# One transpose of the maxima, a masked multiply on VectorE and on-chip transfers for two half copies, in an attention and mixture-of-experts kernel

## The chip, the core and the metric

The kernel runs on one core of a Trainium2 chip. What is measured is the device time of one execution in microseconds (us), as the median of several runs. The core has TensorE (matmuls and transposes, results in PSUM), VectorE, ScalarE, GpSimd, and SyncE, which here only issues DMA transfers. The engines run in parallel and wait for each other by semaphores, all written by hand in this kernel.

## The reference

For 4 x 12 heads of 448 tokens and 64 channels, attention with normed q and k; then a dense two-layer network, then a mixture of 8 experts with one chosen per token. The change touches attention alone.

```python
def _attn_ref(q, k, v, g_q, g_k):           # 4, 12, 448, 64
    def rmsnorm(x, g):
        rms = np.sqrt(np.mean(x * x, axis=-1, keepdims=True) + 1e-06)
        return x / rms * g
    q_n, k_n = (rmsnorm(q, g_q), rmsnorm(k, g_k))
    scores = (1.0 / np.sqrt(64)) * np.matmul(q_n, k_n.transpose(0, 1, 3, 2))
    scores = scores - np.max(scores, axis=-1, keepdims=True)
    attn = np.exp(scores)
    attn = attn / (np.sum(attn, axis=-1, keepdims=True) + 1e-09)
    return np.matmul(attn, v)
# then: r = relu(x @ w_in); g = r * r; x = g @ w_out          (1792 x 768, 2048 wide)
# then: argmax of x @ w_gate picks one of 8 experts per token; relu network of 1024,
#       scaled by its softmax weight and by a sigmoid gate
```

## The kernel before, in words

Attention handles one head per step, for 48 heads. A head's 448 tokens are four groups (TB = 4) of QP = 112. All products are made from a high part in the fast 32-bit format (F32R) and the rest: `q_hh` holds q's high part twice (partitions 0 to 63 and 64 to 127), `k_hl` k's high part (0 to 63) and low part (64 to 127), `k_oh` ones above k's high part, and `q_ml` the negated row maxima in its first row and q's low part in partitions 64 to 127. One product of `k_oh` with `q_ml` and one of `k_hl` with `q_hh` thus give the scores with the maximum already subtracted.

The work of a head is spread over seven steps, and each engine has its own `step(u, m)`, in which the order of the work is written out. In step m:

- TensorE takes the scores of head m (`score_half`, L1077 and L1078), transposes the maxima of head m+1 (`turn_maxima`, L1064: four transposes of a column of 112 into one row of the PSUM bank `turn`), the first half of the rough scores of m+2 (`rough_half`, L1052), probabilities times v of m-1 (`weigh_block`, L1092), between which stand the transposes of the normed q and k of head m+3 into `turn` (`turn_head`, L1041) and the second rough half.
- ScalarE: read_head (L589), exponentials (L556) in two halves with `set_shift` (L563, writes the negated maxima) between, then `high_q` (L570), `high_k` (L576), `high_q_again` (L581, the second copy of q's high part), and the squares of head m+5 (L549).
- VectorE: in four of six steps a reciprocal for a finished pair of heads (`invert`, L801, phases 1 to 4 of `finishing`), the maxima of the rough scores (`max_half`, L778) in two halves with `low_q` (L785) and `low_k` (L791) between, `copy_k` (L795, k's high part into `k_hl`), and the sums of squares of head m+5 (L767, L771).
- GpSimd: normalize (L452), the root (L443), and in two of six steps the scaling of a pair (L458, L460, L465).
- SyncE: loads of q and k of head m+6 (L345, L346; they wait for `normed`), of v of head m+1 (L353; it waits for `weighed`, the end of TensorE's step), and in eight steps a fill of a DRAM buffer (L338).

`turn` is one PSUM bank for both kinds of transposes: `turn_head` waits until the shift of head m+1 has been read out of it (`shift_set`), and `turn_maxima` until head m+2's low k has. Steps -5 to 11 are written out, then a hardware loop of five passes of six steps, then the rest; pairs are finished from step 12 on, in phases counted from a pass's first step, 0. After attention come the dense layer (from L1120) and the experts, which the change leaves alone.

Of the kernel before, what the change touches and what calls it, by code (L numbers as in the profile page):

```python
# [5 lines left out]
F32 = mybir.dt.float32  # L6
# [3 lines left out]
ALU = mybir.AluOpType  # L10
ACT = mybir.ActivationFunctionType
# [3 lines left out]
P = 128  # L15


def attention_moe_kernel(nc, q, k, v, g_q, g_k, w_in, w_out, w_gate, w_output_gate, w1, w2, out):
    B, H, S, D = q.shape
    HEADS = B * H  # L20
    QP, TB = 112, 4
# [25 lines left out]
    with ctx:  # L47
# [3 lines left out]
        def sem(name):  # L51
            return ctx.enter_context(nc.semaphore(name))
# [4 lines left out]
        ident = sb("ident", [P, P])  # L57
# [8 lines left out]

        ident_set = sem("ident_set")
        const_set = sem("const_set")
        ones_set = sem("ones_set")
        gains_loaded = sem("gains_loaded")  # L70
        gains_set = sem("gains_set")
# [8 lines left out]
        q_high = sem("q_high")  # L80
        q_low = sem("q_low")
        k_high = sem("k_high")
        k_low = sem("k_low")
        rough = sem("rough")
        row_max = sem("row_max")
        max_turned = sem("max_turned")
        shift_set = sem("shift_set")
        q_copied = sem("q_copied")
        k_copied = sem("k_copied")
        scored = sem("scored")  # L90
        exped = sem("exped")
        weighed = sem("weighed")
# [50 lines left out]
        def asb(name, shape, dt=F32):  # L143
            return att.enter_context(nc.sbuf_tensor(name, shape, dt))
# [10 lines left out]
        ssq = [asb(f"ssq{r}", [QP, 2, TB]) for r in range(2)]  # L155
        msq = [asb(f"msq{r}", [QP, 2, TB]) for r in range(2)]
        rrms = [asb(f"rrms{r}", [QP, 2, TB]) for r in range(2)]


        q_hh = [asb(f"q_hh{r}", [P, S], F32R) for r in range(3)]  # L160
        k_hl = [asb(f"k_hl{r}", [P, S], F32R) for r in range(3)]
        q_ml = [asb(f"q_ml{r}", [P, S], F32R) for r in range(3)]
# [94 lines left out]
        turn = banks[:, 0, 0:S]  # L257
# [27 lines left out]
        def there(u, m):  # L285

            return not isinstance(u, int) or 0 <= m < HEADS
# [14 lines left out]
        def behind(u, m, n):  # L302

            return not isinstance(u, int) or m >= n
# [9 lines left out]
        def _(sp):  # L314
# [8 lines left out]
            def load(u, m):  # L323

                if there(u, m + 6) and not (isinstance(u, int) and m == FIRST):
                    load_qk(u, m + 6)
                if there(u, m + 1):
                    load_v(u, m + 1)

                if isinstance(u, int) and 0 <= m - (HEADS - 6) < RAW:  # L330
                    c = m - (HEADS - 6)
                    load_chunk(*dense_chunk(c), c)

                if isinstance(u, int) and 4 <= m < 4 + E:
                    e = m - 4
                    if e == 0:
                        sp.wait_ge(fill_set, 2)
                    sp.dma_start(sorted_rows[e * N:e * N + BT].rearrange("(j p) c -> p j c", p=P),  # L338
                                 empty_row[:].unsqueeze(1).broadcast_to([P, 2, ROW])).then_inc(filled, 16)

            def load_qk(u, m):
                i, r = 6 * u + m, m % 3
                if behind(u, m, 3):
                    sp.wait_ge(normed, i - 2)
                sp.dma_start(qk_raw[r][:, 0], q_rows[ds(i, 1)].rearrange("a p t d -> (a p) t d")).then_inc(qk_loaded[r], 16)  # L345
                sp.dma_start(qk_raw[r][:, 1], k_rows[ds(i, 1)].rearrange("a p t d -> (a p) t d")).then_inc(qk_loaded[r], 16)  # L346
# [78 lines left out]
        def _(pool):  # L425
# [2 lines left out]
            pool.affine_select(out=ident[:], in_=ident[:], compare_op=ALU.not_equal, fill=1.0, base=0,  # L428
                               pattern=[[-1, P]], channel_multiplier=1).then_inc(ident_set, 1)
            pool.memset(neg_half[:], -0.5).then_inc(ident_set, 1)  # L430
            for r in range(2):
                pool.memset(v_ones[r][:, :, half(r)[1]], 1.0).then_inc(ones_set, 1)
            pool.memset(ones_c[:], 1.0).then_inc(tri_set, 1)
# [109 lines left out]
        def _(act):  # L543
# [11 lines left out]
                    act.wait_ge(weighed, i - 2)  # L555
                act.activation(prob[r][:, 2 * c:2 * c + 2], score[:, 2 * c:2 * c + 2], ACT.Exp).then_inc(exped, 1)  # L556

            def set_shift(u, m):
                i, r = 6 * u + m, m % 3
                act.wait_ge(max_turned, i + 1)  # L560
                if isinstance(u, int) and m == 0:
                    act.wait_ge(const_set, 6)
                act.activation(q_ml[r][0:1], turn[0:1], ACT.Copy, scale=-1.0).then_inc(shift_set, 1)  # L563

            def high_q(u, m):
                i, r = 6 * u + m, m % 3
                act.wait_ge(turned, i + 1)
# [4 lines left out]
            def high_k(u, m):  # L572
# [1 line left out]
                if isinstance(u, int) and m == 0:  # L574
                    act.wait_ge(const_set, 6)
                act.copy(k_oh[r][D:P], turn[D:P]).then_inc(k_high, 1)  # L576

            def high_q_again(u, m):
                i, r = 6 * u + m, m % 3
                act.wait_ge(q_high, i + 1)  # L580
                act.copy(q_hh[r][D:P], q_hh[r][0:D].bitcast(F32)).then_inc(q_copied, 1)  # L581

            def read_head(u, m):
                i = 6 * u + m
# [19 lines left out]
            def step(u, m):  # L604
                if filling(u, m):
                    square(u, m + 5)
                if there(u, m - 2):
                    read_head(u, m - 2)
                if there(u, m):
                    exp_half(u, m, 0)  # L610
                if there(u, m + 1):
                    set_shift(u, m + 1)
                if there(u, m):
                    exp_half(u, m, 1)
                if there(u, m + 3):
                    high_q(u, m + 3)
                    high_k(u, m + 3)
                    high_q_again(u, m + 3)
                if there(u, m + 5) and not filling(u, m):
                    square(u, m + 5)  # L620
                n, phase = finishing(u, m)
                if phase == 0:
                    set_sums(n, 1)
                if phase == 5:
                    pair_high(n)
                    if not isinstance(n, int):
                        set_sums(n + 1, 0)
                if isinstance(u, int) and m == 11:
                    set_sums(0, 0)
# [122 lines left out]
        def _(dve):  # L752
# [11 lines left out]
            def sums_of_squares(u, m):  # L764
# [5 lines left out]
                    dve.wait_ge(inv_rms, i - 1)  # L770
                dve.tensor_scalar(msq[r][:], ssq[r][:], 1.0 / D, EPS_RMS, ALU.mult, ALU.add).then_inc(mean_sq, 1)  # L771

            def max_half(u, m, c):
                i, r = 6 * u + m, m % 3
                dve.wait_ge(rough, 2 * i + c + 1)
                if c == 0 and behind(u, m, 3):
                    dve.wait_ge(max_turned, i - 2)
                dve.tensor_reduce(maxima[r][:, 2 * c:2 * c + 2], banks[0:QP, 1:3, 0:S], AX_X, ALU.max).then_inc(row_max, 1)  # L778
# [11 lines left out]
                dve.wait_ge(k_high, i + 1)  # L790
                dve.tensor_tensor(k_hl[r][D:P], turn[D:P], k_oh[r][D:P].bitcast(F32), ALU.subtract).then_inc(k_low, 1)  # L791

            def copy_k(u, m):
                r = m % 3
                dve.tensor_copy(k_hl[r][0:D], k_oh[r][D:P].bitcast(F32)).then_inc(k_copied, 1)  # L795

            def invert(n, part):
                cols = slice(part * QP, part * QP + QP)
                if part == 0:
                    dve.wait_ge(sums_set, 2 * n + 2)  # L800
                dve.reciprocal(sums[:, cols], sums[:, cols]).then_inc(sums_inverted, 1)  # L801

            def step(u, m):
                if filling(u, m):
                    sums_of_squares(u, m + 5)
                n, phase = finishing(u, m)
                if n is not None and 1 <= phase <= TB:
                    invert(n, phase - 1)
                if there(u, m + 2):
                    max_half(u, m + 2, 0)  # L810
                if there(u, m + 3):
                    low_q(u, m + 3)
                    low_k(u, m + 3)
                if there(u, m + 2):
                    max_half(u, m + 2, 1)
                if there(u, m + 3):
                    copy_k(u, m + 3)
                if there(u, m + 5) and not filling(u, m):
                    sums_of_squares(u, m + 5)
                if m == FIRST + 1:  # L820
                    set_gain()
# [210 lines left out]
        def _(pe):  # L1032
# [11 lines left out]
            def rough_half(u, m, c):  # L1044
                i, r = 6 * u + m, m % 3
                if c == 0:
                    pe.wait_ge(q_copied, i + 1)
                    pe.wait_ge(k_copied, i + 1)
                if c == 1 or behind(u, m, 1):
                    pe.wait_ge(row_max, 2 * i + c)  # L1050
                for t in range(2 * c, 2 * c + 2):
                    mm = pe.matmul(rough_bank[t % 2], q_hh[r][:, t * QP:(t + 1) * QP], k_hl[r][:], start=True, stop=True)  # L1052
                mm.then_inc(rough, 1)

            def turn_maxima(u, m):

                i, r = 6 * u + m, m % 3
                pe.wait_ge(row_max, 2 * i + 2)
                if there(u, m + 1):
                    pe.wait_ge(k_low, i + 2)  # L1060
                elif isinstance(u, int):
                    pe.wait_ge(k_low, HEADS)
                for t in range(TB):
                    mm = pe.transpose(turn[0:1, t * QP:(t + 1) * QP], maxima[r][:, t:t + 1], ident[0:QP, 0:QP])  # L1064
                mm.then_inc(max_turned, 1)

            def score_half(u, m, c):
                i, r = 6 * u + m, m % 3
# [222 lines left out]
```

## Time and profile before

| | us |
|---|---|
| median of 3 runs | 1221.12 |
| lowest and highest | 1220.99, 1222.73 |
| the profiled execution | 1220.9 |
| its span, first to last instruction | 1218.9 |
| TensorE busy, share of the span | 96% |
| mean granted TensorE clock, share of full | 0.987 |

The profile is of one execution. Attention takes about the first 320 us of its span, the dense layer reaches to about 830, the experts the rest. A name such as L1064 is line 1064 of the kernel. PE is TensorE's matmuls, PEld its weight loads, DVE VectorE, ACT ScalarE, POOL GpSimd, SP (SPq) SyncE. The time of an operation runs from its start to its end; matmuls are pipelined, so that their times overlap. The chain of waits follows the work that ended last back to what released it, and its pieces don't overlap.

### The profile page before, as it was taken

To read this page: it belongs to the slowest core of one execution; us is meant where nothing else is said; L and a number is where in the kernel's file an instruction comes from. 1 tells how busy PE (TensorE), PEld (TensorE's weight loads), DVE (VectorE), ACT (ScalarE), POOL (GpSimd) and SP (SyncE) were. 2 spreads that over 40 slices of the span, in tenths; PEclk is the share of its full clock that TensorE was granted. 3 is DMA by queue.
4 is the path that set the end of the run, shared out by engine and by line. 5 is a ranking of instruction groups with operands and counts; after the bars stand their busy time and mean duration, and the time that the engine had idled before them with its cause. 6 is when DMAs were issued, how large, how long until landed. Compare 5 with 4: busy or idle time off the path is not lost.

```text
span 1218.9 us, 19540 instructions
## 1 busy us (share of the span) xinstructions
PE 1170.1 (96%) x6502; PEld 1027.6 (84%) x6502; DVE 653.2 (54%) x978; ACT 651.5 (53%) x1047; POOL 524.0 (43%) x380
## 2 busy tenths in 40 slices
PE   5999999999999999999999999994999999999997
PEld 3666666666799999999999999994999999999997
DVE  6778888887355446454645442324443444334443
ACT  4888888888544435544444433332544455444544
POOL 5444554454245424453444412231455444454443
PEclk9999999999999999999999999995999999999999
DMA  2253222212333323324233423333566656676654
GB/s 69 72 187 111 56 56 56 56 51 81 111 107 105 110 98 105 104 85 168 77 103 103 160 93 104 104 124 98 192 224 232 214 175 214 207 232 232 216 195 168
DMA packets 181885, 160.22 MB, mean 131 GB/s; under 512 B 31600, under 2 KB 156016, under 8 KB 181840
## 3 DMA queue, kind: packets, MB, share of 16 engines
q1 hardware_dynamic: 178960, 148.01, 38.0%
q0 software_dynamic: 2880, 11.63, 2.5%
q8 instruction: 26, 0.43, 0.1%
q14 instruction: 19, 0.16, 0.0%
HBM read 141.65 MB, written 19.72 MB: 132 GB/s over the span
## 4 chain that ended last, share of the span: by engine, by line
PE 88%; POOL 4%; issue 2%; DVE 2%; ACT 2%; DMA 1%; SPq 0%; POOLq 0%; ACTq 0%; DVEq 0%
PE banks L1092 12%; PE banks L1129 10%; PE banks L1131 10%; PE banks L1130 10%; PE banks L1188 6%; PE banks L1195 6%; PE banks L1192 6%; PE banks L1261 4%; PE banks L1263 4%; PE banks L1262 4%; PE banks L1052 3%; PE banks L1077 3%; PE banks L1078 3%; POOL wout_lo L484 2%; PE banks L1064 2%
## 5 line engine op out<-in xcount | busy, mean ns | idle before, releaser
L484 POOL TENSOR_TENSOR wout_lo<-w_raw,wout_hi 128x768 fp32r<-128x768 f32 x145 | 268.2, 1854 | 445.4 <-ACT wout_hi L643 441.8
L643 ACT CAST wout_hi<-w_raw 128x768 fp32r<-128x768 f32 x146 | 121.7, 834 | 120.6 <-PE banks L1263 77.6
L826 DVE TENSOR_TENSOR win_lo<-w_raw,win_hi 128x768 fp32r<-128x768 f32 x147 | 151.9, 1034 | 30.7 <-ACT win_hi L637 23.6
L1092 PE MATMUL banks<-prob,v_ones 112*128 112x448 f32 x384 | 167.6, 541 | 0.7 <-ACT even_raw L589 0.7
L1188 PE MATMUL banks<-g_hi,wout_lo 128*128 128x448 f32 x384 | 144.0, 375 | 0.3 <-DVE g_lo L835 0.3
L833 DVE TENSOR_TENSOR g_raw<-g_raw 128x448 f32<-128x448 f32 x64 | 54.0, 844 | 166.8 <-ACT g_raw L654 166.7
L1129 PE MATMUL banks<-xhi,win_lo 128*128 128x448 f32 (+1 forms) x384 | 141.1, 367 | 1.1 <-DVE logits L878 1.1
L1195 PE MATMUL banks<-g_hi,wout_hi 128*128 128x448 f32 x384 | 141.9, 369 | 0.0
L1192 PE MATMUL banks<-g_lo,wout_hi 128*128 128x448 f32 x384 | 141.9, 369 | 0.0
L1130 PE MATMUL banks<-xlo,win_hi 128*128 128x448 f32 (+1 forms) x384 | 140.4, 366 | 0.0
L1131 PE MATMUL banks<-xhi,win_hi 128*128 128x448 f32 (+1 forms) x384 | 140.4, 366 | 0.0
L443 POOL TENSOR_TENSOR rrms<-msq,neg_half 112x8 f32<-112x8 f32 x48 | 78.7, 1640 | 138.7 <-DVE msq L771 138.6
L1129 PE MATMUL banks<-xt_hi,win_lo 128*128 128x256 f32 x486 | 136.3, 280 | 1.4 <-DVE xt_lo L1013 1.4
L1131 PE MATMUL banks<-xt_hi,win_hi 128*128 128x256 f32 x486 | 136.7, 281 | 0.0
L1130 PE MATMUL banks<-xt_lo,win_hi 128*128 128x256 f32 x486 | 136.3, 281 | 0.0
L637 ACT CAST win_hi<-w_raw 128x768 fp32r<-128x768 f32 x147 | 121.9, 830 | 0.0
L1261 PE MATMUL banks<-wout_hi,g_lo 128*128 128x384 f32 x320 | 110.8, 346 | 6.3 <-POOL wout_lo L484 6.3
L778 DVE TENSOR_REDUCE maxima<-banks 112x2 f32<-112x896 f32 x96 | 104.8, 1092 | 20.6 <-PE banks L1052 19.1
L1263 PE MATMUL banks<-wout_hi,g_hi 128*128 128x384 f32 x320 | 107.6, 336 | 0.0
L1262 PE MATMUL banks<-wout_lo,g_hi 128*128 128x384 f32 x320 | 107.2, 335 | 0.0
L838 DVE SCALAR_TENSOR_TENSOR g_lo<-banks,g_hi 128x256 fp32r<-128x256 f32 x81 | 34.1, 421 | 112.4 <-ACT g_hi L658 112.4
L1129 PEld LDWEIGHTS banks<-xt_hi,win_lo 128*128 128x128 f32 x486 | 91.7, 189 | 1.8 <-DVE xt_lo L1013 1.8
(146 smaller groups left out, 2365.1 us busy)
## 6 DMA issues: line engine op xcount, KB each, us to landing
w_raw<-in_moe_w_dram SPq DMA_DIRECT2D x168, 384.0 KB, 3.7
w_raw<-in_moe_w_in_dram SPq DMA_DIRECT2D x64, 384.0 KB, 3.9
w_raw<-in_moe_w_out_dram SPq DMA_DIRECT2D x64, 384.0 KB, 4.5
xrow<-sorted_rows SPq DMA_DIRECT2D x11, 772.0 KB, 6.4
sorted_rows<-empty_row SPq DMA_DIRECT2D x8, 772.0 KB, 4.2
qk_raw<-in_q_dram SPq DMA_DIRECT2D x48, 112.0 KB, 2.4
qk_raw<-in_k_dram SPq DMA_DIRECT2D x48, 112.0 KB, 2.2
v_ones<-in_v_dram SPq DMA_DIRECT2D x48, 112.0 KB, 2.5
```

The lines of the kernel that those rows point to most:

```text
L484: pool.tensor_tensor(wout_lo[c % 2][:], w_raw[c % RAW][:, 1], wout_hi[c % 2][:].bitcast(F32), ALU.subtract).then_inc(w_out_low, 1)
L826: dve.tensor_tensor(win_lo[c % 2][:], w_raw[c % RAW][:, 0], win_hi[c % 2][:].bitcast(F32), ALU.subtract).then_inc(w_in_low, 1)
L1092: mm = pe.matmul(weigh, v_ones[r][:, t], prob[m % 3][:, t], start=(t == 0), stop=(t == TB - 1))
L1129: pe.matmul(up_bank[r][:, 0:width], win_lo[r][:, cols], xh(k), start=(k == 0), stop=False)
L1130: pe.matmul(up_bank[r][:, 0:width], win_hi[r][:, cols], xl(k), start=False, stop=False)
L1131: mm = pe.matmul(up_bank[r][:, 0:width], win_hi[r][:, cols], xh(k), start=False, stop=(k == KD - 1))
L1188: pe.matmul(acc, wout_lo[r][:, cols], g_hi[r][:], start=(c == 0), stop=False)
L1192: pe.matmul(acc, wout_hi[r][:, cols], g_lo[r][:], start=False, stop=False)
L1195: mm = pe.matmul(acc, wout_hi[r][:, cols], g_hi[r][:], start=False, stop=(c == C1 - 1))
L1261: pe.matmul(acc, g_lo[r][:, toks], wout_hi[r][:, cols], start=(c == 0), stop=False)
L1262: pe.matmul(acc, g_hi[r][:, toks], wout_lo[r][:, cols], start=False, stop=False)
L1263: mm = pe.matmul(acc, g_hi[r][:, toks], wout_hi[r][:, cols], start=False, stop=(c == C2 - 1))
```

## The change

The maxima of a head are transposed by one transpose (112 x 4 to 4 x 112) instead of four. They lie then in four partitions, and four rows of `q_ml` carry the shift: VectorE multiplies the transposed maxima, read four times over, by a constant that is -1 where row and token group agree and 0 elsewhere (`minus_one_at`, set up at the start on GpSimd). The ones in `k_oh` add the rows up. `set_shift` thus moves from ScalarE, between the exponentials, to VectorE, between the reciprocal and the first half of the maxima. `high_q_again` on ScalarE and `copy_k` on VectorE become two transfers from SBUF to SBUF that SyncE issues in step m for head m+3 (`copy_halves`), between the loads of q and k and that of v; the sums of squares then close VectorE's step directly behind the second maxima. The first rough half waits for the transfers and for `k_low`.

```diff
+        minus_one_at = asb("minus_one_at", [TB, TB, QP])
@@ SyncE, load(u, m)
                     load_qk(u, m + 6)
+                if there(u, m + 3):
+                    copy_halves(u, m + 3)
                 if there(u, m + 1):
                     load_v(u, m + 1)
+            def copy_halves(u, m):
+                i, r = 6 * u + m, m % 3
+                sp.wait_ge(q_high, i + 1)
+                if behind(u, m, 3):
+                    sp.wait_ge(scored, 2 * i - 4)
+                sp.dma_start(q_hh[r][D:P].bitcast(F32), q_hh[r][0:D].bitcast(F32)).then_inc(q_copied[r], 16)
+                sp.wait_ge(k_high, i + 1)
+                sp.dma_start(k_hl[r][0:D].bitcast(F32), k_oh[r][D:P].bitcast(F32)).then_inc(k_copied[r], 16)
@@ GpSimd, at the start
+            pool.memset(minus_one_at[:], 0.0).then_inc(mask_set, 1)
+            pool.wait_ge(mask_set, 1)
+            pool.affine_select(out=minus_one_at[:], in_=minus_one_at[:], compare_op=ALU.not_equal, fill=-1.0, base=0,
+                               pattern=[[-1, TB], [0, QP]], channel_multiplier=1).then_inc(mask_set, 1)
@@ ScalarE
-            def set_shift(u, m):
-                i, r = 6 * u + m, m % 3
-                act.wait_ge(max_turned, i + 1)
...
-                act.activation(q_ml[r][0:1], turn[0:1], ACT.Copy, scale=-1.0).then_inc(shift_set, 1)
-            def high_q_again(u, m):
...
-                act.copy(q_hh[r][D:P], q_hh[r][0:D].bitcast(F32)).then_inc(q_copied, 1)
...
-                if there(u, m + 1):
-                    set_shift(u, m + 1)
...
-                    high_q_again(u, m + 3)
@@ VectorE
+            def set_shift(u, m):
+                i, r = 6 * u + m, m % 3
+                dve.wait_ge(max_turned, i + 1)
...
+                dve.tensor_tensor(q_ml[r][0:TB].rearrange("p (t q) -> p t q", t=TB), turn[0:TB, 0:QP].unsqueeze(1).broadcast_to([TB, TB, QP]),
+                                  minus_one_at[:], ALU.mult).then_inc(shift_set, 1)
-            def copy_k(u, m):
-                r = m % 3
-                dve.tensor_copy(k_hl[r][0:D], k_oh[r][D:P].bitcast(F32)).then_inc(k_copied, 1)
...
                     invert(n, phase - 1)
+                if there(u, m + 1):
+                    set_shift(u, m + 1)
                 if there(u, m + 2):
                     max_half(u, m + 2, 0)
...
                     max_half(u, m + 2, 1)
-                if there(u, m + 3):
-                    copy_k(u, m + 3)
                 if there(u, m + 5) and not filling(u, m):
                     sums_of_squares(u, m + 5)
@@ TensorE, rough_half and turn_maxima
-                    pe.wait_ge(q_copied, i + 1)
-                    pe.wait_ge(k_copied, i + 1)
+                    pe.wait_ge(q_copied[r], 16 * (2 * u + m // 3 + 1))
+                    pe.wait_ge(k_copied[r], 16 * (2 * u + m // 3 + 1))
+                    pe.wait_ge(k_low, i + 1)
-                for t in range(TB):
-                    mm = pe.transpose(turn[0:1, t * QP:(t + 1) * QP], maxima[r][:, t:t + 1], ident[0:QP, 0:QP])
-                mm.then_inc(max_turned, 1)
+                pe.transpose(turn[0:TB, 0:QP], maxima[r][:], ident[0:QP, 0:QP]).then_inc(max_turned, 1)
```

## Rows read from the trace of the kernel before

**Rows 1.** The page's first part: busy us, share of the span, instructions.
```profile
PE 1170.1 (96%) x6502; PEld 1027.6 (84%) x6502; DVE 653.2 (54%) x978; ACT 651.5 (53%) x1047; POOL 524.0 (43%) x380
```
**Rows 2.** Chain of waits, 235 to 260 us: start us, us, what.
```profile
240.60 0.21 PE banks L1077
...
242.22 0.39 PE banks L1064 x4
...
243.77 0.38 PE banks L1041 x4
...
246.83 0.21 PE banks L1077
...
250.00 0.52 PE banks L1041 x4
...
253.19 0.21 PE banks L1077
```
**Rows 3.** Timeline, 249.3 to 253.5 us: start us, us, engine, line, operation.
```profile
249.28 0.52 ACT L563 ACTIVATE q_ml<-banks 1x448 fp32r<-1x448 f32 x1
...
249.91 0.40 PEld L1041 LDWEIGHTS banks<-ident,qk_n 112*128 112x128 f32 x4 [0.64 <-issue]
...
250.62 0.63 ACT L570 ACTIVATE q_hh<-banks,gain 64x448 fp32r<-64x448 f32 x1
...
253.40 0.58 SPq L353 DMA_DIRECT2D v_ones<-in_v_dram  x1
```
**Rows 4.** Timeline of VectorE, 200 to 238 us, a step with a reciprocal.
```profile
226.18 0.68 DVE L785 SCALAR_TENSOR_TENSOR q_ml<-banks,gain,q_hh 64x448 fp32r<-64x448 f32 x1 [0.71 <-ACT q_hh L570]
226.88 0.63 DVE L791 TENSOR_TENSOR k_hl<-banks,k_oh 64x448 fp32r<-64x448 f32 x1
227.54 1.09 DVE L778 TENSOR_REDUCE maxima<-banks 112x2 f32<-112x896 f32 x1
228.55 0.38 DVE L795 CAST k_hl<-k_oh 64x448 fp32r<-64x448 f32 x1
228.96 0.69 DVE L767 TENSOR_REDUCE ssq<-sq 112x8 f32<-112x512 f32 x1
229.68 0.17 DVE L771 TENSOR_SCALAR msq<-ssq 112x8 f32<-112x8 f32 x1
229.76 0.85 DVE L801 RECIPROCAL sums<-sums 128x112 f32<-128x112 f32 x1
230.60 1.09 DVE L778 TENSOR_REDUCE maxima<-banks 112x2 f32<-112x896 f32 x1
```
**Rows 5.** Groups by form, 50 to 300 us: busy us, mean ns of one.
```profile
L1052 PEld LDWEIGHTS banks<-k_hl,q_hh 128*112 128x112 f32 x160 | 25.2, 178 | 15.8 <-issue 8.1 <-DVE maxima L778 7.2
...
L791 DVE TENSOR_TENSOR k_hl<-banks,k_oh 64x448 fp32r<-64x448 f32 x40 | 25.1, 628 | 1.2
...
L563 ACT ACTIVATE q_ml<-banks 1x448 fp32r<-1x448 f32 x40 | 21.2, 530 | 9.5 <-PE banks L1064 9.5
```
**Rows 6.** Timeline of ScalarE, 243.5 to 257 us.
```profile
244.19 0.63 ACT L570 ACTIVATE q_hh<-banks,gain 64x448 fp32r<-64x448 f32 x1 [0.22 <-PE banks L1041]
244.84 0.53 ACT L576 CAST k_oh<-banks 64x448 fp32r<-64x448 f32 x1
```
**Rows 7.** From issue to landing: k's loads (L346), 200 to 280 us, then v's (L353).
```profile
DMA to landing us min/median/max: 2.1/2.2/2.4
...
DMA to landing us min/median/max: 2.3/2.5/2.7
```
**Rows 8.** The page's issues of fills; landing of k's loads behind fills, 56 to 62 us.
```profile
sorted_rows<-empty_row SPq DMA_DIRECT2D x8, 772.0 KB, 4.2
...
DMA to landing us min/median/max: 3.6/3.6/3.7
```
**Rows 9.** Chain of waits at the start, 10 to 30 us.
```profile
17.73 0.91 PE banks L1064 x4
```
**Rows 10.** Timeline of GpSimd at the start.
```profile
4.21 0.46 POOL L437 MEMSET k_oh<- 128x448 f32 x1
```

More of the change, by code:

```diff
@@ L68, in attention_moe_kernel @@
         const_set = sem("const_set")
+        mask_set = sem("mask_set")
         ones_set = sem("ones_set")
@@ L87, in attention_moe_kernel @@
         shift_set = sem("shift_set")
-        q_copied = sem("q_copied")
-        k_copied = sem("k_copied")
+        q_copied = [sem(f"q_copied{r}") for r in range(3)]
+        k_copied = [sem(f"k_copied{r}") for r in range(3)]
         scored = sem("scored")
@@ L556, in exp_half @@
                 act.activation(prob[r][:, 2 * c:2 * c + 2], score[:, 2 * c:2 * c + 2], ACT.Exp).then_inc(exped, 1)
-            def set_shift(u, m):
-                i, r = 6 * u + m, m % 3
-                act.wait_ge(max_turned, i + 1)
-                if isinstance(u, int) and m == 0:
-                    act.wait_ge(const_set, 6)
-                act.activation(q_ml[r][0:1], turn[0:1], ACT.Copy, scale=-1.0).then_inc(shift_set, 1)
             def high_q(u, m):
@@ L576, in high_k @@
                 act.copy(k_oh[r][D:P], turn[D:P]).then_inc(k_high, 1)
-            def high_q_again(u, m):
-                i, r = 6 * u + m, m % 3
-                act.wait_ge(q_high, i + 1)
-                act.copy(q_hh[r][D:P], q_hh[r][0:D].bitcast(F32)).then_inc(q_copied, 1)
             def read_head(u, m):
@@ L771, in sums_of_squares @@
                 dve.tensor_scalar(msq[r][:], ssq[r][:], 1.0 / D, EPS_RMS, ALU.mult, ALU.add).then_inc(mean_sq, 1)
+            def set_shift(u, m):
+                i, r = 6 * u + m, m % 3
+                dve.wait_ge(max_turned, i + 1)
+                if isinstance(u, int) and m == 0:
+                    dve.wait_ge(const_set, 6)
+                    dve.wait_ge(mask_set, 2)
+                dve.tensor_tensor(q_ml[r][0:TB].rearrange("p (t q) -> p t q", t=TB), turn[0:TB, 0:QP].unsqueeze(1).broadcast_to([TB, TB, QP]),
+                                  minus_one_at[:], ALU.mult).then_inc(shift_set, 1)
             def max_half(u, m, c):
```

## The prediction

> **What bounds the kernel now.** I read the busy shares first, then the chain of waits through a few steps of the attention loop, then the timelines of the engines that feed it. TensorE is busy 96% of the span [rows 1]. In the steady loop the chain is TensorE alone: a step (one head) runs from 240.60 to 246.83, 6.23 us, with no piece of another engine [rows 2]. The reader is to see in it the four transposes of maxima, 0.39 us from 242.22, which the change cuts to one, and the four transposes of the next head (L1041), which start 3.17 us into the step and end 0.38 us later. One step in six, from 246.83 to 253.19, is 6.36 us; its L1041 piece takes 0.52 instead of 0.38. There ScalarE wrote the shift at 249.28 to 249.80, the weight load of L1041 followed at 249.91, and the transposes ended 0.14 us late, at 250.52 [rows 2, 3]. So TensorE does wait for the shift once it is late enough. I measure from a step's first score matmul, T. The load was at T+3.08 and cost 0.14, so T+2.94 would have been free, and the signal stands 0.11 ahead of the load: the free deadline for the shift's end is T+2.83, 0.34 us ahead of the transposes' own start. The shares hide what matters next: the order of the work in VectorE's step.
>
> **TensorE's part.** One transpose goes for four: three quarters of 0.39, or 0.292 us a head, all on the path. A transpose of one column of weights and one of 128 take the same (0.39 and 0.38 for four [rows 2]), so one of four columns should too: 0.097. New step: 5.93 us; rough scores of the head after next start at T+1.72, L1041 at T+2.88, its end is T+3.26, the free deadline for the shift is T+2.54. TensorE gains a third wait (k_low), long fulfilled, and its waits now stand behind 0.1 us of work instead of 0.39. No row shows such a place. Bounds: 0 (every wait in the chain above is hidden) and 0.10 a head (the load's 0.11 behind a signal [rows 3]). I take 0 and keep 0.10.
>
> **VectorE's part.** It loses copy_k and gains set_shift between invert and the first maxima reduction. Price of set_shift: 448 columns out of PSUM against SBUF cost 0.628 us on VectorE (L791 in [rows 5]); the same shift cost ScalarE 0.530 (L563 in [rows 5]). I take 0.63; the ends are 0.53 and 0.68 (the scalar_tensor_tensor of rows 4). In a step without a reciprocal VectorE waits for the transpose (T+1.72), starts some 0.05 later and ends at T+2.40, before the deadline. In a step with one it is another matter. The loop is: shift written, L1041, high_q, low_q, low_k, second maxima, sum of squares, mean square, reciprocal, shift. From the rows: shift end to high_q 0.76 (0.11 to the load, 0.61 to the transposes' end [rows 2, 3], 0.04 to ScalarE: 244.15 to 244.19 [rows 2, 6]); high_q to low_q 0.66 (its 0.63 [rows 6] and the gap of 0.03 that its neighbours show); low_q to low_k 0.70, low_k to maxima 0.66; maxima to squares between 1.01 (maxima to copy_k) and 1.12 (a reduction's full 1.09 and a 0.03 gap), taken as 1.10; squares to mean 0.72; mean to reciprocal 0.08; reciprocal to the next instruction 0.84 [rows 4]; set_shift 0.63. The sum is 6.15 us, against TensorE's 5.93. Before, the shift lay on ScalarE and the reciprocal took time that VectorE idled away; now it stands ahead of the shift. Each such step therefore loses 0.22 us. They are the steps in which pairs are finished and squares still summed: phases 1 to 4 of the five passes of the loop, 20 steps, 4.4 us. The first maxima behind set_shift end 1.09 later, ahead of low_q (1.42 after the shift) and just ahead of the second rough half. If no such step lost anything, 4.4 us come back; if set_shift cost 0.68 and the squares came at 1.12, it would be 5.8.
>
> The gap from maxima to squares is where a rule bears. The rows show low_k to maxima at 0.66, its full 0.63 and a gap, but maxima to copy_k at 1.01, short of 1.09 [rows 4]. The Trainium skill (VectorE: DVE Perf Modes, section "Two Vector instructions with no wait between them") says that an instruction whose input starts in another quadrant of partitions than the last read of the same memory starts only once the earlier ones have finished. Both rows agree. By it the squares, which read the low partitions after low_k read the high ones, come at 1.12 and the sum grows by 0.4 us; without it they could come at 1.01, and it shrinks by 1.8 us.
>
> **ScalarE's part.** It loses set_shift and high_q_again, about 1.1 us a step, and adds nothing. It was the late one only in the sixth step, where high_q began at 250.62, straight behind the exponentials [rows 3]. The old 0.14 us there goes, in five steps: 0.7. But pair_high and two set_sums still stand in ScalarE's row there, behind GpSimd's pair; I put high_q 0.1 late, which reaches the shift of the next step: 0.5 given back. It is an estimate; bounds 0 and 0.14.
>
> **The copies.** Two transfers of 112 KB a head on SyncE's queue. high_q starts 0.04 after L1041 ends, at T+3.30; high_k starts 0.65 later and takes 0.53 [rows 6], so its end is T+4.48. SyncE issues v's load 0.21 after its signal (253.19 to 253.40, an issue of 0.58 [rows 2, 3]): the q copy is issued at T+4.14 to T+4.72 at the latest, and the k copy starts there, by T+4.7. No row shows an on-chip transfer. Nearest: the k loads of the same 112 KB, 2.2 us from the start of the issue to landing, 2.1 to 2.4 in steady steps; v loads 2.5, 2.3 to 2.7 [rows 7]; and 3.6 us for a load behind a 772 KB fill, which itself takes 4.2 [rows 8]. I take 2.2, the same size and place in the queue. The copy lands at T+6.9. The rough scores start at T+5.93+1.72=T+7.65 and want the signal 0.34 ahead, at T+7.31. The cover is 0.4 us: a landing of up to 2.6 us costs nothing, above that every tenth costs 4.5 us over 45 heads. A fill (eight steps) is issued behind v's load at the step's start and lands 4.2 us later, about when the copies are issued. Behind the copies SyncE issues v's load, which waits for the end of the step anyway, and then q's and k's, so in the loop the copies hold nothing up.
>
> The Trainium skill (DMA: Bandwidth & Descriptors, section "Anatomy of one DMA") gives about 2.0 us fixed and the bytes at 436 GB/s for a transfer issued by GpSimd; an estimate by it is 2.26 us for 112 KB, and the sum would stay. No run here shows an on-chip one yet.
>
> **The start.** TensorE runs there at half speed: the maxima of the first head take 0.91 us to their end [rows 9]. GpSimd gets a memset and a select more ahead of its other memsets of 0.46 us each, whose last starts at 4.21 [rows 10] and ahead of its first work: about 1 us later. Head 0's rough scores wait for a transfer instead of two copies, some 0.6 us more. Against it two maxima transposes save 0.55 us each at half speed. By the chain redrawn to head 1's maxima I get 0.5 us gained; bounds: 1.5 lost and 1.0 gained.
>
> **The sum**, against the profiled execution: 1220.9 us, of which the span is 1218.9. Heads 2 to 47: 46 x 0.292 = 13.4 gained; start 0.5; old stall 0.7; 20 x 0.22 = 4.4 and 0.5 given back. Net 9.7: 1211.2. The median of the runs shown is 1221.12, 0.2 above that execution, so I predict 1211.4. After attention TensorE is again bound alone, and what is saved before it should stay saved.
>
> **Rivals.**
> (a) Everything is hidden. It takes a loop with the reciprocal of 5.93 or less: shorter gaps than in rows 3 and 4, or TensorE needing no 0.34 us of lead. It gives 1211.4 - 4.4 - 0.5 = 1206.5.
> (b) More is given back: 0.68 for set_shift, 1.12 for the squares (1.4 us) and a bubble at TensorE of up to 0.10 a head (4.8 us), which could eat into the rest. It gives 1213.5 to 1218.
> (c) Slower: the k copy lands late in each step. From a landing of 2.6 us on TensorE waits, at 2.6 + 9.7/45 = 2.82 us nothing is left. With the 3.6 us of the load behind the fill the price is 45 x 1.0 = 45 us: 1256. For it: v's 2.5 to 2.7 [rows 7] stands at the edge. Against it: k's 2.2 is for the same size, and no HBM read is in it.
> (d) It doesn't do what it says: the one transpose takes as long as four, because its 0.1 us doesn't cover the weight load behind it (0.18 us for L1052 by itself [rows 5]). At most 0.08 x 46 = 4 us are lost, 1215.5; it counts under (b).
>
> **How the numbers follow.** Forecast (1209 to 1213.5) 0.5; (a) 0.2; (b) and (d) 0.13; nearly nothing left, by (b) or a little of (c), 0.06; (c) 0.11. Within 0.2%, about what a measurement here can tell from no change, is 1218.7 to 1223.6. So faster 0.83, same 0.06, slower 0.11. The range of 8 in 10 takes in (a) and most of (b): 1205.5 to 1217.
>
> **What would show it.** The chain after: one piece of 0.10 for L1064, step 5.93 in the first twelve heads. In steps with a reciprocal about 6.15, with L1041's piece near 0.6 and its load behind VectorE's set_shift. In the sixth, 6.0. Row for set_shift: 0.63. Landing of k_hl copies: 2.2, and no wait of L1052 for a DMA. Wrong would be: steps of 5.93 everywhere (then the lead or a gap is misread), steps above 5.93 without a reciprocal (a bubble or the shift at its deadline), or L1052 released by a DMA (then the landing, not VectorE, sets the step).

## The result, and the profile after

| | before | after |
|---|---|---|
| median, us | 1221.92 (4 runs) | 1212.35 (4 runs) |
| lowest and highest, us | 1220.99, 1223.2 | 1211.59, 1212.88 |
| the profiled execution, and its span | 1220.9, 1218.9 | 1211.59, 1209.7 |

The ratio is 0.9917, with a 95% interval of 0.9905 to 0.993. The forecast was 1211.4 in a range of 1205.5 to 1217. The changed lines in the profile after: L1073 is the one transpose of the maxima (L1064 before), L1050 `turn_head` (L1041), L1062 the rough scores (L1052), L1085 and L1086 the scores (L1077, L1078), L783 the masked multiply on VectorE, L582 `high_q` (L570), L810 the reciprocal (L801), L791 the maxima (L778), L798 and L804 the low parts, L771 and L775 the squares' sums, L352 and L354 the copies.

The page's first part (against [rows 1]), and the issues of the two kinds of copies with their median us to landing:

```profile
PE 1159.8 (96%) x6358; PEld 1014.6 (84%) x6358; DVE 659.4 (55%) x978; ACT 605.4 (50%) x951; POOL 525.4 (43%) x382
...
q_hh<-q_hh SPq DMA_DIRECT2D x48, 112.0 KB, 2.1
k_hl<-k_oh SPq DMA_DIRECT2D x48, 112.0 KB, 2.3
```

The chain of waits through two steps of a pass, the answer to [rows 2]:

```profile
241.16 0.38 PE banks L1050 x4
...
244.22 0.21 PE banks L1085
...
245.84 0.10 PE banks L1073
...
247.11 0.57 PE banks L1050 x4
...
250.37 0.20 PE banks L1085
...
253.25 0.47 PE banks L1050 x4
...
256.39 0.21 PE banks L1085
```

The maxima take 0.10 us instead of 0.39. Steps without a reciprocal are 5.94 us (6.23 before). The first step with one in a pass, from 244.22, is 6.15, with L1050 at 0.57; the three behind it are 6.02 or 6.03, with L1050 at 0.45 to 0.47. This holds from the second pass on; the first pass has two longer steps, of 6.26 and 6.52, to which the copies come late. In the steps with a reciprocal VectorE's timeline, the answer to [rows 4], shows what TensorE waits for:

```profile
216.33 0.55 DVE L783 TENSOR_TENSOR q_ml<-banks,minus_one_at 4x448 fp32r<-4x448 f32 x1
216.81 1.07 DVE L791 TENSOR_REDUCE maxima<-banks 112x2 f32<-112x896 f32 x1
218.30 0.68 DVE L798 SCALAR_TENSOR_TENSOR q_ml<-banks,gain,q_hh 64x448 fp32r<-64x448 f32 x1 [0.42 <-ACT q_hh L582]
219.01 0.63 DVE L804 TENSOR_TENSOR k_hl<-banks,k_oh 64x448 fp32r<-64x448 f32 x1
219.67 1.09 DVE L791 TENSOR_REDUCE maxima<-banks 112x2 f32<-112x896 f32 x1
220.79 0.69 DVE L771 TENSOR_REDUCE ssq<-sq 112x8 f32<-112x512 f32 x1
221.51 0.17 DVE L775 TENSOR_SCALAR msq<-ssq 112x8 f32<-112x8 f32 x1
221.59 0.84 DVE L810 RECIPROCAL sums<-sums 128x112 f32<-128x112 f32 x1
222.36 0.55 DVE L783 TENSOR_TENSOR q_ml<-banks,minus_one_at 4x448 fp32r<-4x448 f32 x1
```

From one L783 to the next it is 6.03 us, and in it there is one wait, 0.42 us for `high_q`, which itself waits for L1050 and so for L783. That is the loop of the prediction, and it closes in 6.02, not in 6.15.

The 6.15 of the first such step needs one more cause, and ScalarE's timeline has it. The scores start at 232.34 in the first step shown here, and at 238.28 in the second, the one ahead of 244.22:

```profile
235.63 0.63 ACT L582 ACTIVATE q_hh<-banks,gain 64x448 fp32r<-64x448 f32 x1 [0.72 <-PE banks L1050]
...
238.28 0.57 ACT L609 CAST xhi<-x_full 128x448 f32 x1 [0.81 <-POOL x_full L479]
...
239.90 1.73 ACT L575 ACTIVATE prob<-banks 112x896 f32<-112x896 f32 x2
241.65 0.63 ACT L582 ACTIVATE q_hh<-banks,gain 64x448 fp32r<-64x448 f32 x1
```

`high_q` starts 3.29 us into the first and 3.37 into the second. There ScalarE had waited for GpSimd's pair (`pair_high`, L609), and its exponentials ended only at 241.63. The 0.08 us pass through `low_q` and the squares to the reciprocal, which starts another 0.04 later behind the mean square than in the other steps (0.12 instead of 0.08), and so to the shift. So 6.15 is 5.94 with 0.08 for the loop, 0.08 for `high_q` and 0.04 there, up to rounding.

**Where the time went.** The dense layer's first matmul starts at 322.09 us before and at 310.93 after, so attention gave 11.16 us. The whole execution gave 9.3, so 1.9 us were lost behind attention. The next section has that too.

### The profile page after: what moved, and what is told of

Read it like the earlier page. It is cut to its first block, busy times and chain, and to the rows that moved or that the text cites. A ratio compares the mean times of both kernels' runs of the same rounds, so it can differ in the third digit from the quotient of the medians.

```text
span 1209.7 us, 19332 instructions
## 1 busy us (share of the span) xinstructions
PE 1159.8 (96%) x6358; PEld 1014.6 (84%) x6358; DVE 659.4 (55%) x978; ACT 605.4 (50%) x951; POOL 525.4 (43%) x382
## 4 chain that ended last, share of the span: by engine, by line
PE 88%; POOL 4%; issue 2%; ACT 2%; DVE 2%; DMA 1%; POOLq 0%; ACTq 0%; DVEq 0%; SPq 0%
PE banks L1100 12%; PE banks L1139 10%; PE banks L1137 10%; PE banks L1138 10%; PE banks L1196 6%; PE banks L1200 6%; PE banks L1203 6%; PE banks L1269 4%; PE banks L1271 4%; PE banks L1270 4%; PE banks L1062 3%; PE banks L1085 3%; PE banks L1086 3%; PE banks L1050 2%; POOL wout_lo L503 2%
## 5 line engine op out<-in xcount | busy, mean ns | idle before, releaser
L791 DVE TENSOR_REDUCE maxima<-banks 112x2 f32<-112x896 f32 x96 | 103.8, 1081 | 2.8 <-PE banks L1062 1.0
```

## The experiments

The first number for each is its time; the times of single steps are read from the starts of the scores in its trace, the end of attention from the first matmul of the dense layer.

**The transfers alone (e1_copies).** The kernel before with

```diff
+                if there(u, m + 3):
+                    copy_halves(u, m + 3)          # SyncE
...
-                    high_q_again(u, m + 3)         # ScalarE
-                    copy_k(u, m + 3)               # VectorE
```

> The kernel before with the two on-chip transfers alone (four transposes and the shift on ScalarE stay). My theory: the transfers land 2.1 to 2.3 us after their issue and are hidden in the loop; TensorE's four transposes keep the step at 6.23 us. ScalarE loses 0.56 us a step, so the step of 6.37 in each of five passes becomes 6.23 (0.7 us less). At the start head 0's rough scores wait for a transfer, 0.6 us more. Total within 1 us of the kernel before. Rival (transfers are late in the loop): steps above 6.23 everywhere, L1052's successor released by a DMA, more than 3 us slower.

Measured: 1220.98 us (10 runs) against 1222.48, ratio 0.999 (0.9981 to 1.0). All loop steps are 6.23 or 6.22, the sixth too; attention ends at 321.25, 0.84 us earlier. Head 0's rough scores start at 13.37 instead of 12.71, released by the transfer. So the transfers are hidden in the loop, and what the old step of 6.37 lost was ScalarE's. At the start the 0.66 us don't last: head 2's scores begin at 34.57, against 34.69 in the kernel before. The first mechanism stands, the rival is out.

**The transpose and the masked multiply alone (e2_mask).**

```diff
-                for t in range(TB):
-                    mm = pe.transpose(turn[0:1, ...], maxima[r][:, t:t + 1], ident[0:QP, 0:QP])
+                pe.transpose(turn[0:TB, 0:QP], maxima[r][:], ident[0:QP, 0:QP]).then_inc(max_turned, 1)
@@ set_shift from ScalarE to VectorE; both half copies stay where they were
```

> The kernel before with one transpose and the masked multiply on VectorE alone (both half copies stay on ScalarE and VectorE). My theory: steps without a reciprocal 5.94 us. In the steps with one the loop through VectorE is that of the changed kernel (6.02) with the copy's 0.41 in it and 1.01 instead of 1.12 behind the maxima: 6.32 us, 0.09 above the kernel before. Over attention 28 x 0.29 gained and 20 x 0.09 lost: about 6 us less than before, 1215 to 1216. Rival (VectorE has slack and the loop doesn't bind): 5.94 in all steps, 1207.

Measured: 1220.49 us (10 runs), ratio 0.9988 (0.9978 to 0.9997); 5 us above what I expected. The steps came out as worked out, 5.94 and 6.32, but for one per pass, which took 6.85 to 6.92. VectorE's timeline around it, with GpSimd's instruction (L458) and TensorE's load (L1056):

```profile
246.09 1.04 POOL L458 TENSOR_TENSOR qk_n<-qk_raw,rrms 112x512 f32<-112x512 f32 x1
246.21 1.18 DVE L808 CAST k_hl<-k_oh 64x448 fp32r<-64x448 f32 x1
247.42 0.69 DVE L771 TENSOR_REDUCE ssq<-sq 112x8 f32<-112x512 f32 x1
248.14 0.17 DVE L775 TENSOR_SCALAR msq<-ssq 112x8 f32<-112x8 f32 x1
...
248.64 0.61 DVE L783 TENSOR_TENSOR q_ml<-banks,minus_one_at 4x448 fp32r<-4x448 f32 x1 [0.33 <-issue]
249.37 0.39 PEld L1056 LDWEIGHTS banks<-ident,qk_n 112*128 112x128 f32 x4 [1.05 <-issue]
```

`copy_k`, here L808, takes 1.18 us instead of 0.38 in this one step of a pass. GpSimd's normalize (L458) runs beside it, later than in other steps because it stands behind the scaling of a pair, and the copy ends at 247.39, 0.26 us behind the normalize. In the kernel before it was the same: 0.89 us at that place, from 247.23 to 248.12, where the normalize (L452) ran from 246.82 to 247.86; there it stood in nobody's way. VectorE's turn of the hardware loop adds 0.33 us in front of the shift. Both now lie ahead of the shift, and TensorE's next load waits for it. So the multiply on VectorE pays little while the copy stays. Attention ends 0.84 us earlier with the transfers alone, 0.97 with the transpose and the multiply alone, and 11.16 with both; in the time of the whole that is about 0.1% for each part (for the transfers the interval reaches no change) and 0.8% together.

**The masked multiply twice (e8_shift_twice).**

```diff
+                dve.tensor_tensor(spare[0:TB, 0:S]..., turn[0:TB, 0:QP]..., minus_one_at[:], ALU.mult)
                 dve.tensor_tensor(q_ml[r][0:TB]..., turn[0:TB, 0:QP]..., minus_one_at[:], ALU.mult).then_inc(shift_set, 1)
```

> The changed kernel with the masked multiply done twice, first into a spare tile (0.48 us more on VectorE ahead of each shift). My theory: steps with a reciprocal 6.02 + 0.48 = 6.50 us; in the others the shift is written 0.48 later, and the slack to TensorE's deadline is about 0.14, so they lose about 0.34: 6.28. Rival (no deadline 0.34 us ahead of the transposes, only their own start): the others lose 0.14 or nothing.

Measured: 1231.58 us, one run. Steps with a reciprocal 6.55 or 6.56, the others 6.29 to 6.31. Both within 0.05 of the theory. A delay of 0.53 us in a step without a reciprocal costs 0.36, which is what a deadline 0.34 us ahead of the transposes gives; the rival, 0.14 or nothing, is out. Two lines of VectorE and the load behind them, in a step without a reciprocal:

```profile
211.15 0.61 DVE L783 TENSOR_TENSOR spare<-banks,minus_one_at 4x448 f32<-4x448 f32 x1 [0.35 <-PE banks L1075]
211.69 0.60 DVE L785 TENSOR_TENSOR q_ml<-banks,minus_one_at 4x448 fp32r<-4x448 f32 x1
```
```profile
212.41 0.39 PEld L1052 LDWEIGHTS banks<-ident,qk_n 112*128 112x128 f32 x4 [0.86 <-issue]
```

The load (L1052 here) stands 0.12 us behind the shift's end at 212.29, as in [rows 3].

**The reciprocal behind the first maxima (e3_invert).** In the changed kernel:

```diff
-                n, phase = finishing(u, m)
-                if n is not None and 1 <= phase <= TB:
-                    invert(n, phase - 1)
                 if there(u, m + 1):
                     set_shift(u, m + 1)
                 if there(u, m + 2):
                     max_half(u, m + 2, 0)
+                n, phase = finishing(u, m)
+                if n is not None and 1 <= phase <= TB:
+                    invert(n, phase - 1)
```

> The changed kernel with the reciprocal moved behind the shift and the first half of the maxima, where VectorE idles for high_q. My theory (the reciprocal ahead of the shift makes the steps of 6.02 to 6.15 us): VectorE's loop becomes 5.73 us, under TensorE's 5.94, so all steps are 5.94 and L1050's piece is 0.38. 2.4 us less over five passes: ratio 0.990 to 0.9905 to the kernel before, 1210. Rival (ScalarE's sums or GpSimd's pair make the first step of each pass late): the 6.15 stays and only 3 x 0.09 x 5 = 1.3 us go; second rival: the first rough half's maxima or the second maxima become late, then nothing is gained.

Measured: 1210.74 us, ratio 0.9909 (0.9893 to 0.9926). Every step with a reciprocal in the passes is 5.94 or 5.95: the 6.15 is gone with the 6.02, so both need the reciprocal ahead of the shift. But the step ahead of them, 5.94 in the changed kernel, is now 6.13 in most passes, and attention ends at 310.12, only 0.8 us earlier. The chain there has no late L1050 but a late weigh block, and ScalarE's timeline says why:

```profile
202.24 0.57 ACT L609 CAST xhi<-x_full 128x448 f32 x1 [1.01 <-POOL x_full L479]
...
203.43 0.53 ACT L596 COPY even_raw<-banks 128x448 f32 x1
204.08 0.30 PEld L1100 LDWEIGHTS banks<-prob,v_ones 112*128 112x128 f32 x2 [0.30 <-issue]
```
```profile
202.04 0.20 PE banks L1085
...
204.17 0.93 PE banks L1100 x2
...
208.17 0.20 PE banks L1085
```

`read_head` (L596) frees the bank of the weigh block. It ends at 203.96, the load follows 0.12 later, and the block takes 0.93 us to its end instead of 0.75. `read_head` stood behind `pair_high` (L609) and `set_sums`, and `pair_high` waited for GpSimd's pair. The wait was in the changed kernel too. There, behind the longer steps, GpSimd had the pair scaled 0.11 us ahead of the step's start (238.17, against scores from 238.28) instead of 0.09 behind it (202.13, against 202.04), and the weigh block wasn't late; what was left is the 0.08 us of `high_q` above.

**GpSimd's pair ahead of its root (e9_pool_first).** On top of e3_invert:

```diff
-                if there(u, m + 5):
-                    inverse_rms(u, m + 5)
                 n, phase = finishing(u, m)
                 if phase == 4:
-                    if there(u, m + 5):
-                        pool.wait_ge(inv_rms, 6 * u + m + 6)
                     scale_pair(n)
+                if there(u, m + 5):
+                    inverse_rms(u, m + 5)
```

> The changed kernel with the reciprocal moved as in e3_invert, and GpSimd's scaling of a pair put ahead of the root instead of behind it. In e3_invert the step of 6.13 per pass has a late weigh block: ScalarE's read_head stands behind pair_high, which waits for GpSimd's pair, which waits for the root, which waits for VectorE's mean square; the scaling itself needs only the fourth reciprocal, 3 us older. My theory: all steps of the passes 5.94 us, 5 x 0.19 = 0.95 less than e3_invert over attention, 2.5 to 3.4 less than the changed kernel. Rival (the late step is a pass's turn of the hardware loop, not ScalarE's row): 6.13 stays.

Measured: 1209.12 us, ratio 0.989 (0.9872 to 0.9909). All steps from the second pass on are 5.94, attention ends at 308.92, 2.0 us earlier than in the changed kernel, where the theory had 2.5 to 3.4. The rival is out. VectorE's timeline in a step with a reciprocal (L808 here) shows it in what was idle time before `low_q`:

```profile
209.66 1.07 DVE L789 TENSOR_REDUCE maxima<-banks 112x2 f32<-112x896 f32 x1
210.65 0.83 DVE L808 RECIPROCAL sums<-sums 128x112 f32<-128x112 f32 x1
211.52 0.68 DVE L796 SCALAR_TENSOR_TENSOR q_ml<-banks,gain,q_hh 64x448 fp32r<-64x448 f32 x1
```

**The mask set up late (e10_best).** On top of it, GpSimd's memset and select of the mask moved from its first instructions to its step -2:

```diff
+                if isinstance(u, int) and m == -2:
+                    pool.memset(minus_one_at[:], 0.0).then_inc(mask_set, 1)
...
```

> As e9_pool_first, and GpSimd sets up the mask late, at its step -2, where it idles, instead of ahead of its first work. My theory: the first transposes come 0.8 us earlier (at 7.97 as in the kernel before, not 8.79), and 0.8 us remain of it at the end of attention unless TensorE's full clock begins later. Attention ends near 306 to 307 us (dense layer's first matmul), against 310.9 in the changed kernel; total 1207 to 1208, ratio 0.988. Rival (the start is set by the transfers and the clock): nothing gained over e9_pool_first.

Measured: 1208.76 us, ratio 0.9891 (0.9874 to 0.9907), and attention ends at 309.35, not near 306 to 307: nothing gained. The first transposes do start at 8.00 instead of 8.78, but head 0's rough scores at 13.56 against 13.44. Ahead of `high_q` ScalarE squares head 2, whose load it waits for until 9.47 us (9.36 in e9_pool_first); the mask's set-up had been hidden behind that. The rival holds. One step of the first pass took 6.75, and its chain shows the weak side of the change:

```profile
97.11 0.64 ACT q_hh L581
97.75 0.02 issue
97.76 0.05 SPq L351
97.81 0.05 issue
97.86 3.62 DMA q_hh<-q_hh
101.48 0.54 issue
102.02 0.66 PE banks L1061 x2
```

A copy that lands in 2.1 us elsewhere took 3.62 here, and TensorE stood still for it.

**One and two more transfers between the copies (e6_one_more, e7_two_more).**

```diff
                 sp.dma_start(q_hh[r][D:P].bitcast(F32), q_hh[r][0:D].bitcast(F32)).then_inc(q_copied[r], 16)
+                for j in range(1):                                   # 2 in e7_two_more
...
+                    sp.dma_start(spare[0:D, cols], q_hh[r][0:D].bitcast(F32)).then_inc(dummy[j][r], 16)
                 sp.wait_ge(k_high, i + 1)
```

> The changed kernel with one more on-chip transfer of 112 KB (into a spare tile) between the q and the k copy of each head, so that the k copy is issued about 0.5 us later. The k copy is issued 4.65 us into a step now and lands 2.3 us later, T+6.95; my deadline is T+7.31 to T+7.4. Theory: it lands at T+7.5 to T+7.6 then, and every step of attention grows by 0.1 to 0.25 us. Rival (the cover is larger than I worked out, 0.6 us or more): steps of 5.94 stay.

> As e6_one_more with two such transfers, so that the k copy is issued about 1.1 us later than in the changed kernel. Theory: another 0.55 to 0.65 us on each step beyond e6_one_more, 6.6 to 6.8 us; slower than the kernel before by some 20 us. Rival (transfers overlap so that the issue isn't what counts): less than 0.4 beyond e6_one_more.

Measured, one run each: 1219.92 and 1253.04 us. The steps are 5.95 to 6.04 in the first heads and 6.14 to 6.2 in the passes with one more, about 6.6 and 6.8 to 6.9 with two, but for single ones that are longer still (up to 7.5). With one more that is what the theory had for the passes, and a little less in the first heads; with two the kernel is 31 us slower than the one before, where the theory had some 20. The rivals are out: the transfers' cover is real and small. From e6_one_more:

```profile
235.57 0.60 SPq L360 DMA_DIRECT2D k_hl<-k_oh  x1
237.99 0.27 PEld L1068 LDWEIGHTS banks<-k_hl,q_hh 128*112 128x112 f32 x2 [0.34 <-issue]
```

The k copy, issued at 235.57, lands some 2.3 us later; the load of the rough scores follows at 237.99, and that step is 0.21 us late. Its scores start at 236.31 in the chain, so the signal was wanted at about 1.35 us into the step, 7.29 after the start of the step before. In the changed kernel, in the step from T = 238.28, the copy is issued at T+4.65 and lands at T+6.95: the cover is 0.34 us.

**The same kernels again (r1_after, r2_pool_first, r3_before).** No edit: the changed kernel, e9_pool_first and the kernel before.

> The changed kernel again, for its time beside that of r2_pool_first on one chip and for a second profile. Theory on what followed attention: in the first profile TensorE's clock was at its lower level for 10.24 us ahead of the routing, against 6.83 us in the kernel before, and the time behind attention was 1.9 us longer. If that is chance of where the clock's fall lies, a second profile of the same kernel may show 3.41, 6.83 or 10.24 us and a time behind attention between 895 and 899 us; attention itself ends again at 311 us (first matmul of the dense layer). Rival (the change itself lengthens that stretch): 10.24 us and 898.8 us again.

> e9_pool_first again beside the changed kernel. Theory: attention ends 2.0 us earlier than in the changed kernel, at 309 us, all steps of the passes but one or two of the first at 5.94; median 1.5 to 3 us below r1_after. Rival (the gain is within what the clock gives and takes): no difference that can be told.

> The kernel before again, for a second profile: attention ends at 322.1 us as in the first. Theory: the stretch at the lower clock ahead of the routing is 3.41, 6.83 or 10.24 us, and the time behind attention follows it (about 1.7 us for each 3.41).

Measured: r1_after 1211.6 us, ratio 0.9915 (0.9902 to 0.9929); r2_pool_first 1209.94, ratio 0.9902 (0.9887 to 0.9917); r3_before 1221.23 in its one run. Attention ends at 311.30, 308.73 and 322.05. So e9_pool_first's attention is shorter by 2.0 and 2.6 us in two pairs of profiles. In time its medians are 3.2 and 1.7 us below the changed kernel's; the intervals of the ratios overlap, so that the size of that gain is open, while both versions are clear of the kernel before.

What is lost behind attention is looked for in the stretch between the last read of the dense layer's sums by VectorE and the last piece of rows turned, ahead of the routing (its ends are from the chains of waits). The view is of busy time in that window, with the granted clock behind the engines. Before, after, r1_after, e3_invert, e9_pool_first:

```profile
817.15:825.48 8.33, 7.77 (x56) 7.77 (x57) 2.78 (x8) 1.80 (x4) 0.00 (x0) 0.72 0.00 1
```
```profile
806.18:815.95 9.77, 9.21 (x56) 9.21 (x57) 2.78 (x8) 1.80 (x3) 0.00 (x0) 0.61 0.01 3
```
```profile
806.23:815.72 9.49, 8.93 (x56) 8.93 (x57) 2.78 (x8) 1.80 (x3) 0.00 (x0) 0.62 0.01 3
```
```profile
805.85:814.09 8.24, 7.68 (x56) 7.68 (x57) 2.78 (x8) 1.79 (x4) 0.00 (x0) 0.73 0.01 3
```
```profile
804.63:811.59 6.96, 6.40 (x56) 6.40 (x57) 2.78 (x8) 1.80 (x3) 0.00 (x0) 0.87 0.01 4
```

The same 56 matmuls take 6.40 to 9.21 us, by the share of the stretch in which TensorE's clock was at 2.4 rather than 1.2 GHz. After loses 1.44 us to before here, of its 1.9. Behind attention e3_invert and after are the same code, and differ by 1.5 us; two profiles of one kernel are alike (9.77 and 9.49; 8.33 and, in r3_before, 8.35; 6.96 and, in r2_pool_first, 7.08).

The table has how long the granted clock stays at its lower level after its fall in this stretch, beside the time from the dense layer's first matmul to the end of the span:

| lower clock, us | kernels | behind attention, us |
|---|---|---|
| 10.24 | after, r1_after, e1_copies | 898.8, 898.4, 898.9 |
| 6.83 | before, r3_before, e3_invert, e10_best | 896.8, 897.2, 897.4, 896.8 |
| 3.4 | e9_pool_first, r2_pool_first | 897.5, 896.8 |

Each kernel that was profiled twice shows its value twice, so in the profiles it isn't chance from run to run. r1_after has the numbers of the rival, 10.24 and close to 898.8, but the change as such doesn't lengthen the stretch: e3_invert, e9_pool_first and e10_best have the change and a shorter one, and e1_copies has the long one with an attention only 0.84 us shorter. The long stretch costs about 1.7 us. The theory on r3_before, that the time follows the stretch throughout, fails at the short one, which gives nothing back behind attention. Two profiles of a kernel don't say what its other executions do: the four of e9_pool_first reach from 1206.77 to 1211.14 us, with mean granted clocks of 0.985 to 0.988. What sets the moment of the fall wasn't tried, so why one kernel has the long stretch and another not stays open. The other 0.5 us of the 1.9 are not traced.

## Why the prediction was right, and where it was off

The total is right within 1 us, by two misses that nearly cancel: attention gave 11.2 us where the sum had 9.7, and 1.9 us went behind it where the sum had nothing. That the two cancel to within 0.5 us is luck. Step by step:

- **TensorE's part.** Right. One transpose of four columns is 0.10 us, a free step 5.94 where I had 5.93. There is no bubble: neither its upper bound of 0.10 a head nor rival (d) shows.
- **The deadline 0.34 us ahead of L1041.** Right; it was read from one step of the trace before, and e8_shift_twice found it at the predicted size (6.30 against 6.28).
- **VectorE's loop in steps with a reciprocal.** The mechanism is right, e3_invert and e8_shift_twice show it. Its size is the term that was mis-sized: 6.15 us a round forecast, 6.02 measured, so a steady step loses 0.09 instead of 0.22. Two of its parts: reciprocal to shift 0.76, not 0.84 (222.36 from 221.59), since the shift starts before the reciprocal's end; and the multiply 0.55 where it follows closely, against 0.63 taken. The first step with a reciprocal in a pass loses 0.21, of which the loop is 0.08. A pass costs 0.21 + 3 x 0.09 = 0.48 and five would cost 2.4 us, not 4.4 (in the first pass the late copies stand in place of two of these losses). The count of 20 steps misses one: the step from 280.33, just behind the loop of passes, still has squares to sum and takes 6.10.
- **Maxima to squares.** 1.12 (220.79 from 219.67), the upper end. That is what the Trainium skill's rule on starts in another quadrant (VectorE: DVE Perf Modes, section "Two Vector instructions with no wait between them") gives: by that rule, the trace agrees.
- **ScalarE's part.** The old stall went in all five passes. `high_q` behind the pair was expected 0.1 late and is 0.08 late, and as expected it reaches the shift of the next step. That is a good part of the first reciprocal's 0.21, and of the 0.16 of the step from 280.33; over attention it is about 0.4 us, where the sum had 0.5. The step in which it happens takes 5.94, not the 6.0 that the prediction looked for.
- **The copies.** Issued at T+4.65 (forecast: by 4.7), landing 2.3 us (2.2), cover 0.34 us (0.4). The forecast that they stay hidden holds in the steady steps. It missed late landings. Four pairs of copies land late, issued near 67, 97, 116 and 291 us, the q copies in 3.1 to 3.3 us instead of 2.1, the k copies in 2.5 to 3.2 instead of 2.3. The steps behind them are longer than their like elsewhere by 0.07, 0.11, 0.5 and 0.2 us, together about 0.9; the longest wait is 0.32 us, in the step from 117.48. They are no accident of one run: r1_after, e3_invert, e9_pool_first and r2_pool_first, too, have q copies of 2.7 to 3.5 us at these four places. SyncE's issues are long there too, 1.82 us for the k load at 95.38 (0.37 to 0.38 in steady steps) and 1.58 for the k copy at 116.09 (0.60). What holds them up wasn't tried. That is rival (c) on a small scale.
- **The start.** By head 2's first score 0.92 us were gained (34.69 to 33.77 in the chains; 0.73 between r3_before and r1_after), where the sum had 0.5 and that head's own 0.3. The parts were otherwise than I had them: the mask's set-up costs nothing (e10_best), head 0's transfer 0.64 (12.71 to 13.35), and TensorE got to full pace earlier. In head 0's scores the matmuls follow each other every 0.37 us at first and every 0.20 from 23.3 us on; in the kernel before all eight of them, to 24.6, keep 0.37, and the four transposes at 26.10 are the first at the higher pace throughout (0.58 us, against 0.98 for the first four at 7.97). The granted clock reads 1.00 at both paces there, so this is told by the matmuls alone.
- **Behind attention.** "What is saved before it should stay saved" is the step that failed: 1.9 of 11.2 us were given back, 1.44 of them in the stretch where the granted clock was at its lower level for 10.24 us instead of 6.83.

The forecast with its chance of 0.5 was the right one of the cases; in attention alone the time fell between it and rival (a).

## What to carry to other kernels

Where one engine is busy without a gap, look for the loop that closes through the others: sum the distances between starts, not the durations, and set the sum against the busy engine's step. An instruction that is put into such a loop must be charged with everything that stands ahead of it in its engine's order; here the reciprocal ahead of the shift (0.76 us), and in e2_mask the copy (up to 1.18), cost more than the multiply itself (0.55). Moving the reciprocal by one place, and GpSimd's pair ahead of the root, took the loss out of the loop again. Half copies given to the DMA queue free two engines, but their cover has to stand the late landings, a microsecond above the median, and not the median alone. And unchanged code far behind a change can cost more afterwards: here 1.4 us were lost where TensorE's clock stayed low for longer, for a reason that stays open.

## What the runs showed that I had not expected

- A copy on VectorE of 64 x 448 took 0.38 us alone and 1.18 us beside GpSimd's normalize, in the middle of the chain (e2_mask).
- On-chip transfers of 112 KB land in 2.1 to 2.3 us, like loads from DRAM of that size, with late ones at 2.6 to 3.6 at the same four places of attention, in the changed kernel and in e3_invert, e9_pool_first and e10_best.
- VectorE's turn of the hardware loop stands in the timeline as 0.33 us of "issue" ahead of the next instruction; in e2_mask that instruction is the shift, which TensorE awaits.
- Two profiles of one kernel agree on how long the clock is low ahead of the routing, while kernels with the same code there differ by up to 2.8 us of matmul time.
